# First expert in two parts of 256 rows, its weights rounded on chip, and batch 0's values loaded in two halves

## The edit

Expert 0's unit of 448 rows becomes two parts of up to 256 rows each. The first part takes the first 256 sorted rows (or as many as the first eight tiles have for expert 0), and starts when these eight tiles are scattered; its products are interleaved on TensorE, ScalarE and VectorE with the routing of tiles 10 and 11. The second part takes the rows behind it. The products on zeros behind attention are gone. `w_hi` of expert 0 is no longer loaded: ScalarE rounds it from `w_raw`, in blocks of one up group or one down group, and VectorE subtracts. The routing groups are now 0 to 4, 5 to 7, 8 and 9, 10 and 11, and parts of the routing move into the attention loop. Of batch 0's values the first six windows are loaded by SyncE's queue and the others by ScalarE's; the scores of step 3 are computed before the values of step 0. Lines that only shift the tables of positions and clear rows are left out below.

```diff
+PART = 2 * P
+EARLY_TILES = 8
+EARLY_BLOCKS = (("up", 0), ("up", 1), ("down", 0), ("up", 2), ("down", 1), ("up", 3), ("down", 2), ("down", 3))
...
-GROUP_OF = ((0, 5), (5, 8), (8, 11), (11, 12))
-RANK_BANK = (7, 7, 0, 1)
-RAW_AT = (6, 7, 8, 9, 9, 10, 10, 11)
+GROUP_OF = ((0, 5), (5, 8), (8, 10), (10, 12))
+RANK_BANK = (7, 7, 0, 7)
+RAW_AT = (6, 6, 7, 8, 9, 10)
...
+        def load_windows(eng, b, at, to, landed):
+            windows = bass.AP(tensor=v.tensor, offset=v[b, at * HALF].offset, ap=[[DM, HALF + 32], [HALF * DM, to - at], [1, DM]])
+            eng.dma_start(v_all[b][0:HALF + 32, at:to, :], windows).then_inc(landed, 16)
...
+        def early_block(w, i):
+
+            kind, g = EARLY_BLOCKS[i]
+            if kind == "down":
+                return piece(w, 0, KD + g)
+            return w[:, 0:W2AT].rearrange("p (k n) -> p k n", k=KD)[:, :, g * FT * P:(g + 1) * FT * P]
...
+            load_windows(sp, 0, 0, HPB // 2, v_in[0])
...
-            load_values(sp, 1)
+            load_windows(sp, 1, 0, HPB - 1, v_in[1])
...
-            for k in range(PIECES):
-                sp.wait_ge(pv_done, RAW_AT[k])
+            sp.dma_start(x_sorted[0:4 * P, :].rearrange("(p j) d -> p j d", j=4),
+                         zrow[:, :].unsqueeze(1).broadcast_to([P, 4, DM])).then_inc(zeros_done, 16)
+            for k in (6, 7, 0, 1, 2, 3, 4, 5):
+                if k < len(RAW_AT):
+                    sp.wait_ge(pv_done, RAW_AT[k])
                 dst, rows = piece(w_raw, 0, k), w_source(0, k)
...
+            def load_part(slots, row):
+                for i, t in enumerate(slots):
+                    at = row if i == 0 else row + i * P if isinstance(row, int) else sp.snap(row + i * P)
+                    sp.dma_start(xb[:, t, :], x_sorted[bass.ds(at, P), :]).then_inc(head.xb_in[t], 16)
...
+            sp.wait_ge(scattered, 32 * EARLY_TILES)
+            sp.wait_ge(scores_done, NT)
+            load_part((2, 3), 0)
...
             sp.wait_ge(scattered, 32 * NT)
-            load_rows(head, 0, HEAD)
+            sp.wait_ge(half_ready, 2)
+            second = sp.value_load(t_half[0:1, 0:1], min_val=0, max_val=PART)
+            load_part((0, 1), second)
             sp.wait_ge(tables_ready, 1)
...
-            def first_hi(k, tiles):
-                pool.wait_ge(pv_done, tiles)
-                load_hi(0, 0, w_source, k)
 
...
-            first_hi(0, TPB)
-            first_hi(1, TPB)
             key_windows(9)
-            first_hi(2, TPB + 1)
-            first_hi(3, TPB + 1)
             key_windows(10)
-            first_hi(4, TPB + 2)
-            key_windows(11)
             pool.wait_ge(zeros_done, 16)
...
-            first_hi(6, TPB + 3)
-            scatter(4)
-            first_hi(7, TPB + 3)
...
+            for t in range(*GROUP_OF[0]):
+                if t == 2:
+                    key_windows(11)
+                scatter(t)
...
             for g in range(1, len(GROUP_OF)):
                 pool.wait_ge(pos_ready, g + 1)
+                if GROUP_OF[g][0] == EARLY_TILES:
+                    pool.wait_ge(head.xb_in[2], 16)
+                    pool.wait_ge(head.xb_in[3], 16)
                 for t in range(*GROUP_OF[g]):
                     scatter(t)
             pool.wait_ge(scores_done, NT)
             pool.wait_ge(tables_ready, 1)
             e = pool.value_load(t_ord[0:1, 1:2], min_val=0, max_val=E - 1)
-            pool.wait_ge(head.xb_in[3], 16)
+            pool.wait_ge(head.xb_in[1], 16)
             load_weights(1, e, 1, w_source)
             pool.wait_ge(pieces_split, PIECES)
             split_weights(1, 1)
...
+            def early_round(i):
+                kind, g = EARLY_BLOCKS[i]
+                for k in range(KD) if kind == "up" else (KD + g,):
+                    act.wait_ge(raw_first[k], 16)
+                act.activation(early_block(w_hi, i), early_block(w_raw, i), ACT.Copy).then_inc(early_hi, 1)
+
+            def up_early(i):
...
+            load_windows(act, 0, HPB // 2, HPB - 1, v_rest_in)
+            load_last_window(act, 0, v_rest_in)
             key_windows(0)
...
             ends = {to: g for g, (at, to) in enumerate(GROUP_OF)}
-            for s in range(NT + 1):
+            for s in range(NT):
+                if s == 1:
...
+            def first_head():
+                last = ends[NT]
+                for i in range(2):
+                    x_split(head, i, xa_hi, i, P, 4 + i)
+                x_to_logits(NT)
+                early_round(2)
+                noise_exp(last)
+                up_early(0)
+                noise_ln(last)
+                up_early(1)
+                for i in range(2, FT * 3):
+                    early_round(i + 1)
+                    up_early(i)
+                early_round(7)
+                up_early(6)
+                up_early(7)
+                for i in range(2):
+                    x_split(head, 2 + i, x_hi, i, P)
+                for t in range(2):
+                    y_copy(head, t, t, P)
+                for i in range(KF):
+                    up_split(head, KF + i, PART, i)
+                    if i == 1:
+                        act.wait_ge(gd_ready, 1)
+                        act.activation(gate[:, :], gap[:, :], ACT.Exp).then_inc(ge_ready, 1)
+                turned_head(1)
+                for t in range(2):
+                    y_copy(head, 2 + t, 2 + t, P)
+
             def do_head(p):
...
+            def early_count():
+
+                dve.tensor_scalar(half[:, :], ps[:, 7, L_HALF:L_HALF + 1], float(PART), None, ALU.min).then_inc(half_ready, 1)
+                dve.wait_ge(half_ready, 1)
+                dve.tensor_copy(t_half[:, :], half[:, :]).then_inc(half_ready, 1)
 
...
             for s in range(NT):
-                if s in (7, 10):
-                    route_chosen(s // 10)
-                if s + 1 < NT:
+                if s == 7:
+                    route_chosen(0)
+                if s == 10:
+                    route_c(1)
+                    early_count()
+                if s == 0:
+                    maxima(1)
+                elif s == 1:
+                    maxima(3)
+                elif 3 < s + 1 < NT:
                     maxima(s + 1)
                 dve.wait_ge(turned, 2 * s + 1)
...
                 if s >= 1:
                     read_logits(s - 1)
                 if s in (5, 8):
                     route_a(s // 8)
-                if s in (6, 9):
-                    route_top(s // 9)
-                if s in (7, 10):
-                    route_c(s // 10)
                 if s == NT - 1:
+                    split_first(0)
+                if s in (6, 9, 11):
+                    route_top({6: 0, 9: 1, 11: 2}[s])
...
+                if s in (9, 11):
+                    route_chosen(s // 10 + 1)
+                if s == 7:
+                    route_c(0)
+                if s == 10:
...
             (cnt, key, after, base_e, order, more, room, steps, cumx, cumi, x_from, x_last, shift, base_p,
-             over_e, over_x, over_l, over_y) = (tb[:, i, :] for i in range(18))
+             over_e, over_x, over_l, over_y, kept) = (tb[:, i, :] for i in range(19))
             iota = cst[:, C_IOTA:C_IOTA + E]
             ecap = cst[:, C_ECAP:C_ECAP + E]
             sq = [tb3[:, i, :].rearrange("p (a e) -> p a e", e=E) for i in range(8)]
             gt, hot_p, cg, ho, hb, lower, hot_b, picked = sq
 
+            for i in range(2):
+                x_split(head, i, xa_lo, xa_hi, i, P, 4 + i)
+            route_c(2)
+            split_first(1)
+            read_logits(NT - 1)
+            route_a(3)
+            up_early(0)
+            split_first(2)
+            up_early(1)
+            route_top(3)
+            up_early(2)
+            split_first(3)
+            route_chosen(3)
+            up_early(3)
+            route_c(3)
+            split_first(4)
+            up_early(4)
+            split_first(5)
+            up_early(5)
+            split_first(6)
+            up_early(6)
...
+            scores(3)
             values(0)
             for s in range(1, NT):
-                if 2 < s + 1 < NT:
+                if s == 10:
+                    ranks(1)
+                    early_counts()
...
+            def first_rows():
+                for t in range(2, 4):
+                    pe.wait_ge(head.xb_in[t], 16)
+                    turn_rows(t, P, head, 2 + t)
+                turn_x(NT - 1)
+                pe.wait_ge(head.xlo_ready, 2)
+                pe.wait_ge(rank_read, 3)
+                logits(NT - 1)
+
+            def first_part():
+
+                def up_early(g):
+                    pe.wait_ge(pieces_split, early_at("up", g))
+                    up(head, 0, 0, xa_hi, xa_lo, PART, g)
+
+                def down_early(g, between=None):
+                    pe.wait_ge(pieces_split, early_at("down", g))
+                    down(head, 0, 0, PART, g, between, ha_hi, ha_lo)
+
+                up_early(0)
+                up_early(1)
```

(140 more changed lines are left out.)

203 lines of the change are left out of this document (105 added, 98 removed).

## What the kernel has to compute

```python
# attention (per head): scores in a window of +-15 keys, and on 24 block maxima
a = np.exp(scores_all - max); a = a / (a.sum(-1) + 1e-9)
x = np.matmul(a, np.concatenate([v, v_block_means], axis=2))   # -> (1536, 512)
# experts
noisy = x @ w_gate + np.log1p(np.exp(x @ w_noise)) * noise      # (1536, 8)
top2 = np.argpartition(-noisy, 2, axis=1)[:, :2]; top2_w = softmax of the two
for e in range(8):
    for k in range(2):
        mask = top2[:, k] == e
        out[mask] += top2_w[mask, k, None] * (np.maximum(x[mask] @ w1[e], 0.0) @ w2[e])
# dense network
r = np.maximum(out @ w_in, 0.0); y = (s * (r * r) + b) @ w_out
```

## The kernel as it stood

| | |
|---|---|
| median of 3 runs | 729.26 us (725.98 to 729.66) |
| the profiled execution | 729.01 us, its span 727.2 us |
| TensorE busy (matmul) | 691.7 us, 95% |
| TensorE busy (weight load) | 566.3 us, 78% |
| VectorE busy | 267.0 us, 37% |
| ScalarE busy | 206.8 us, 28% |
| GpSimd busy | 317.8 us, 44% |
| moved by DMA | 135.12 MB, mean 186 GB/s |

### One profiled run, no edit

How to read it: one execution, slowest core, us unless ns; L and a number is a source line. 1 busy time by engine, 2 the same in 40 slices (tenths; PEclk the granted TensorE clock), 3 DMA queues, 4 the chain that set the end, 5 groups by cost and what they waited for, 6 DMA issues and landing times.

```text
span 727.2 us, 10290 instructions
## 1 busy us (share of the span) xinstructions
PE 691.7 (95%) x4002; PEld 566.3 (78%) x4006; DVE 267.0 (37%) x537; ACT 206.8 (28%) x483; POOL 317.8 (44%) x293
## 2 busy tenths in 40 slices
PE   8699867998999999999999999999999999999995
PEld 3277753887878888888989898888888888888883
DVE  6257776582121210212121235745505235052220
ACT  3167861112121220312222212412314123242121
POOL 2135674468989658485788762502021020200002
PEclk9799977899999999999999999999999999999998
DMA  9985896973969769394889798942012020100001
GB/s 241 228 243 120 264 344 222 362 247 105 323 219 335 249 215 378 90 391 157 300 307 329 242 319 311 363 172 59 0 59 59 0 59 1 58 1 0 1 1 58
DMA packets 57258, 135.12 MB, mean 186 GB/s; under 512 B 9429, under 2 KB 11733, under 8 KB 57213
## 3 DMA queue, kind: packets, MB, share of 16 engines
q0 software_dynamic: 30256, 88.03, 35.9%
q1 hardware_dynamic: 26957, 46.47, 21.3%
HBM read 108.87 MB, written 24.67 MB: 184 GB/s over the span
## 4 chain that ended last, share of the span: by engine, by line
PE 86%; DVE 5%; DMA 3%; ACT 2%; issue 1%; SPq 1%; POOL 1%; POOLq 0%; DVEq 0%
PE ps L339 26%; PE ps L341 25%; PE ps L340 25%; DMA v_all<-in_v_dram 2%; PE ps L1355 2%; PE ps L1298 1%; PE ps L1281 1%; PE ps L1261 1%; PE ps L1240 1%; PE ps L1229 1%; POOL x_sorted L500 1%; ACT prob L622 1%; PE ps L1441 1%; PE ps L1290 1%; DMA xb<-x_sorted 1%
## 5 line engine op out<-in xcount | busy, mean ns | idle before, releaser
L469 POOL TENSOR_TENSOR w_lo<-w_raw,w_hi 128x1024 fp32r<-128x1024 f32 x56 | 133.7, 2437 | 30.7 <-DVE w_lo L842 16.4
L1072 DVE SCALAR_TENSOR_TENSOR h_lo<-ps,h_hi 128x448 fp32r<-128x448 f32 (+1 forms) x64 | 38.3, 599 | 209.3 <-ACT h_hi L670 209.2
L339 PE MATMUL ps<-w_hi,h_hi 128*128 128x512 f32 x232 | 93.2, 402 | 0.0
L339 PE MATMUL ps<-x_hi,w_hi 128*128 128x448 f32 (+1 forms) x256 | 91.6, 358 | 1.2 <-DVE x_lo L1066 1.2
L341 PE MATMUL ps<-x_hi,w_lo 128*128 128x448 f32 (+1 forms) x256 | 91.2, 356 | 0.0
L340 PE MATMUL ps<-x_lo,w_hi 128*128 128x448 f32 (+1 forms) x256 | 91.2, 356 | 0.0
L340 PE MATMUL ps<-w_lo,h_hi 128*128 128x512 f32 x232 | 90.8, 392 | 0.0
L341 PE MATMUL ps<-w_hi,h_lo 128*128 128x512 f32 x232 | 90.8, 391 | 0.0
L670 ACT ACTIVATE h_hi<-ps 128x448 fp32r<-128x448 f32 (+1 forms) x64 | 33.6, 525 | 196.5 <-PE ps L341 196.5
L576 POOL DMA_INDIRECT out_dram<-osb,ord_i x12 | 11.6, 965 | 151.7 <-ACT osb L735 151.7
L1151 DVE SCALAR_TENSOR_TENSOR sqr<-relu,sbb 128x512 f32<-128x512 f32 x48 | 36.2, 753 | 113.0 <-ACT relu L723 112.2
(11 more groups left out here) (200 smaller groups left out, 1106.0 us busy)
## 6 DMA issues: line engine op xcount, KB each, us to landing
w_hi<-in_w_pieces_dram POOLq DMA_DIRECT2D x64, 512.0 KB, 13.2
w_raw<-in_w_pieces_dram POOLq DMA_DIRECT2D x56, 512.0 KB, 13.7
x_sorted<-zrow SPq DMA_DIRECT2D x8, 896.0 KB, 15.4
xb<-x_sorted SPq DMA_DIRECT2D x24, 256.0 KB, 8.3
y_sorted<-ysb SPq DMA_DIRECT2D x24, 256.0 KB, 2.0
v_all<-in_v_dram SPq DMA_DIRECT2D x2, 2112.0 KB, 19.3
w_raw<-in_w_pieces_dram SPq DMA_DIRECT2D x8, 512.0 KB, 5.6
w_hi<-in_w_in_dram POOLq DMA_DIRECT2D x8, 512.0 KB, 8.2
```

Source lines behind the costliest of these rows:

```text
L339: pe.matmul(acc, l_hi, r_hi, start=start, stop=False, skip_group_check=True)
L469: pool.tensor_tensor(piece(w_lo, slot, k), piece(w_raw, slot, k), piece(w_hi, slot, k).bitcast(F32), ALU.subtract).then_inc(pieces_split, 1)
L1072: dve.scalar_tensor_tensor(out=h_lo[:, at, i % FT, 0:rows], in0=ps[:, i % FT, 0:rows], scalar=0.0, in1=h_hi[:, at, i % FT, 0:rows].bitcast ...
```

## On the chip

Run time went up by 8.9%.

The changed kernel takes 793.01 us (median of 10, 791.44 to 795.85), the kernel before 728.27 us beside it: a ratio of 1.089 (95% interval 1.086 to 1.092), 65 us slower. The span of the profiled execution grew from 727.2 to 788.5 us.

The account below looks back on a forecast made before the run. From the experts on, TensorE's steady row of matmuls was taken to bound the kernel, so expert 1's start decided: 729.3 - 15 (earlier start) + 1 = 715 us, with a range of 707 to 725 us.

Parts of the forecast that it names:

- a steady row of matmuls: TensorE from the experts to the end: gain or loss is only the time at which expert 1's unit can begin.
- The step of the sum that failed: Expert 0's second part: about 24 us with four turns, ending near 160 us, 15 us sooner.
- first part forecast at 108: Expert 0's first 256 rows: run from about 108 us, paced by VectorE, to 132 or 134 us.
- second part forecast near 136: Expert 0's remaining rows: start near 136 us, about 11 us from last scatter (near 120 us) to first product.
- expected them in time: Expert 1's weights: loads start 5 us later, but splits no longer wait for VectorE's late ones, so no delay.
- The attention loop: Attention: halved value load and earlier third scores worth 0 to 1 us, which the busier loop may give back.
- the halved load of values: Attention: together with the earlier third scores, worth 0 to 1 us.
- the rival that the forecast named: Expert 0's parts: 256-column products take 0.2 us, adding 8 us each; attention ends 4 us later; about 733 us; slower at 0.06.
- The early start: Expert 1's unit: begins near 160 us instead of near 175 us, 15 us sooner.

## Looking back

### Why the prediction was wrong

The forecast was 715 us, 13 us faster. The kernel took 793 us, 65 us slower. The forecast took the kernel behind attention and expert 0 for a steady row of matmuls, and so asked only when expert 1's unit (the products of the second expert) can begin: at 160 us, 15 sooner. That left out everything that the change does behind that point, and the time of the start was wrong too.

- **The main cause is one transfer that the forecast did not look at.** The change fills 824 rows of the result array with zeros during expert 1's unit, written as 103 groups of 8 rows. It runs on one of the 16 DMA engines (a DMA share of 0.07 and 25 to 26 GB/s for 30 us, with nothing else running, where the trace reads 1.10 and 402 GB/s with all engines busy). It stands in SyncE's queue ahead of the stores of results and the loads of later rows. Four stores that took 4.6 us to issue took 71.8 us, and TensorE stood for 47.5 us, followed by 3.1 us at a low clock. With 104 groups instead of 103 the kernel took 742.3 us, 50.7 us less, and the kernel before with this fill alone took 779.5 us instead of 726.9. The Trainium skill has the rule ("DMA: Bandwidth & Descriptors", Why a DMA increments its semaphore by 16 and not by 1): a transfer uses the largest number up to 16 that divides the size of the slowest dimension on both of its sides. 103 is prime. By that rule 103 groups run on one engine, and the trace agrees (0.07); for 104 it gives 13 engines, which no row here counts.
- **The step of the sum that failed: that the second part would end 24 us after it starts, and expert 1 begin at 160.** The starts were well placed: first part forecast at 108, measured 109.7; second part forecast near 136, measured 138.97; in part that is luck, since in the six traces with the change the first part starts between 109.3 and 114.1 us. But expert 1 began at 179.9 us (175.0 before). VectorE computes the order of the tokens and the tables for rows beyond a unit's size (the overflow tables) between the splits of the last hidden values. GpSimd now splits expert 1's weights at that time; the forecast saw only that these splits no longer wait for VectorE, and expected them in time. Where a small VectorE operation meets a split it takes 2.0 to 2.3 us instead of 0.2, and TensorE waited 13.2 us. With the fill mended, holding GpSimd back until the tables were done cut that wait to 4.2 us and made the kernel 7.3 us faster; moving both tables to expert 1's unit made it 9.9 us faster. So most of the wait was the overlap, and the 6 us that the tables take by themselves were the rest. The Trainium skill ("SBUF — State Buffer", SBUF: two separate sides) says that VectorE and GpSimd share one pair of ports as an exclusive lock, held for the whole instruction, and that VectorE needs it for operations with two SBUF inputs and for those in a mode that uses two ports. The trace agrees as far as it goes: the products of the table have two inputs and wait (2.33 us), and a reduction with one input inside a split takes 0.25 us. A TENSOR_SCALAR with one input waits as well (2.19 us); that it ran in such a mode is not shown.
- **A third loss could not be seen in a wait.** A new tile of 64 bytes a partition moves every tile behind it by 64 bytes, and the products of the dense network slow from 89.02 to 90.55 us a chunk. With the tile placed elsewhere the pace came back and the kernel took 736.3 instead of 742.3 us, 6.0 us less. The weights lie in front of the tile and did not move; which of the other operands minds its address is not shown.
- **The attention loop was mis-sized.** It was put at 0 to 1 us gained, or given back. From VectorE's scaling of the first token tile to that of the last it takes 72.5 to 72.8 us in six traces with the change, and 66.3 and 67.5 in two without it. The whole loss is in the last four steps (30.7 us from step 7 to step 11 instead of 23.3), where parts of the routing and the first weight split now stand; one such split, 1.22 us, is in the chain of work ahead of the last tile. No run undid these moves, so that cause is argued only. In the profiled executions the last step ended just 2.84 us later, because the first one came 3.6 us earlier; but in traces of the same loop the first one falls between 31.5 and 36.4 us, so what the halved load of values is worth is not shown.
- **Of the rival that the forecast named, one half came true.** It feared that products of 256 columns would take 0.2 us as those of 448 do. They follow each other every 0.118 us (0.115 by 0.45 ns a column). It also feared a fuller loop that delays the end of attention by 4 us, and the loop is indeed 5 to 6.5 us longer; the forecast had it in the rival and not in the sum.
- **The early start itself is worth nearly what was forecast.** With the fill, the tile and the overflow tables mended, expert 1 began 59.4 us behind the last attention step instead of 73.3, which is 13.9 us sooner. The longer loop took back 6.3 of them. Expert 1 began at 168.4 us, 6.65 us before the kernel before, and the kernel took 722.3 and 723.7 us in two executions against a median of 726.9; that is too few for an interval, and two further executions took 739.4 and 740.2 us.

The terms from the medians: 793.0 to 742.3 by the fill, to 736.3 by the tile, to about 723 (two executions) by moving the overflow tables, against 726.9 for the kernel before.

### What to carry to other kernels

Price every transfer that a change adds, also one off the path of the moment: look at how its outermost size divides, and at what stands behind it in its queue. A prime count of groups turned 1.6 MB into 47 us of idle TensorE. Size a stage that gets more work by itself, not by the end of a chain that also moved for other reasons. When a wait between two engines goes, ask what they now do at the same time; and after adding even a small tile, compare the pace of stages that were not changed.

### What the runs showed of the hardware

- A transfer on one engine held up the issue of later transfers in its queue: four stores took 71.78 us to issue behind 103 groups and 4.68 us behind 104. For the last 30 us of that only a sixteenth of the DMA engines' time was used (a share of 0.07 against 1.10 with all busy).
- Several of VectorE's table operations of 8 to 64 columns took 2.0 to 2.3 us beside a GpSimd split of 2.34 us, and 0.2 us without one; a reduction inside a split took 0.25 us.
- Moving the tiles behind the weights by 64 bytes changed the pace of the dense network, most of it products of 512 columns, by 1.7% (90.55 against 89.02 us a chunk), with the granted clock at 1.00 in both.
